# A last second layer issued in three portions, around the entry to a group of routed experts

**Trace summary.** The page is one execution under the profiler, slowest core; times in us unless marked ns, Lnnn a source line. Parts: engine busy times, 40 slices in busy tenths (PEclk is TensorE's granted clock), DMA queues, the critical chain, the costliest instruction groups (busy, mean ns, idle before and its releaser), DMA issues.

```text
span 905.2 us, 13596 instructions
## 1 busy us (share of the span) xinstructions
PE 861.1 (95%) x4892; PEld 719.3 (79%) x4892; DVE 547.8 (61%) x1083; ACT 340.8 (38%) x726; POOL 301.1 (33%) x253
## 2 busy tenths in 40 slices
PE   6799999967999999979999999999999999999998
PEld 5688888855666665747768889889898999899886
DVE  6999999999999999853562533333141422342111
ACT  5455555635665665513552512222030311122010
POOL 7886677648686779421010400000000000000000
PEclk9589999987999999969999999999999999999999
DMA  9320000042363553237292600202002200000001
GB/s 205 100 94 25 13 13 13 13 154 68 118 232 107 208 188 129 69 112 251 60 328 90 244 27 1 94 0 93 1 4 90 93 0 0 0 0 0 35 23 46
DMA packets 49394, 75.60 MB, mean 84 GB/s; under 512 B 24624, under 2 KB 24624, under 8 KB 49328
## 3 DMA queue, kind: packets, MB, share of 16 engines
q1 hardware_dynamic: 43088, 60.62, 19.9%
q0 software_dynamic: 4160, 13.63, 4.9%
q10 hardware_dynamic: 2080, 0.52, 0.3%
HBM read 63.49 MB, written 11.27 MB: 83 GB/s over the span
## 4 chain that ended last, share of the span: by engine, by line
PE 74%; POOL 11%; issue 7%; DVE 4%; ACT 2%; DMA 1%; POOLq 0%; DVEq 0%; ACTq 0%; SPq 0%
PE bank L1553 17%; PE bank L1555 17%; PE bank L1554 17%; PE bank L1728 6%; PE bank L1614 6%; POOL att L679 5%; PE bank L1602 3%; POOL att L682 3%; PE bank L1548 2%; PE bank L1584 2%; PE bank L1713 2%; POOL v_one L639 1%; DVE work L1140 1%; PE bank L1697 1%; DVE top L1145 1%
## 5 line engine op out<-in xcount | busy, mean ns | idle before, releaser
L1145 DVE MAX8 top<-work 128x8 f32<-128x576 f32 x216 | 152.5, 744 | 0.0
L679 POOL TENSOR_SCALAR att<-sc,top 128x576 f32<-128x576 f32 x70 | 120.9, 1727 | 82.4 <-DVE top L1145 82.2
L1553 PE MATMUL bank<-xT,w1h 128*128 128x384 f32 x384 | 128.7, 335 | 1.5 <-DVE w1l L1382 1.5
L1490 DVE SCALAR_TENSOR_TENSOR hT<-bank,hT 128x384 fp32r<-128x384 f32 x96 | 52.9, 557 | 126.7 <-ACT hT L1043 124.7
L1555 PE MATMUL bank<-xT,w1h 128*128 128x384 f32 x384 | 128.4, 334 | 0.0
L1554 PE MATMUL bank<-xT,w1l 128*128 128x384 f32 x384 | 128.3, 334 | 0.0
L1043 ACT ACTIVATE hT<-bank 128x384 fp32r<-128x384 f32 x96 | 46.9, 492 | 195.4 <-PE bank L1555 192.2
L1555 PE MATMUL bank<-w2l,hT 128*128 128x512 f32 x288 | 112.2, 390 | 0.0
L1554 PE MATMUL bank<-w2h,hT 128*128 128x512 f32 x288 | 112.2, 390 | 0.0
L1553 PE MATMUL bank<-w2h,hT 128*128 128x512 f32 x288 | 112.1, 389 | 0.0
L1140 DVE MATCH_REPLACE8 work<-top,work 128x576 f32<-128x576 f32 x144 | 106.5, 746 | 0.0
(11 more groups left out here) (278 smaller groups left out, 1435.1 us busy)
## 6 DMA issues: line engine op xcount, KB each, us to landing
w_raw<-in_moe_w_dram SPq DMA_DIRECT2D x92, 512.0 KB, 5.7
q_raw<-in_q_dram SPq DMA_DIRECT2D x18, 128.0 KB
v_one<-in_v_dram POOLq DMA_DIRECT2D x18, 128.0 KB, 5.0
out_dram<-x_tok SPq DMA_DIRECT2D x9, 256.0 KB, 2.0
y_dram<-zero POOLq DMA_DIRECT2D x2, 1024.0 KB, 7.2
w_early<-in_moe_w_dram SPq DMA_DIRECT2D x4, 512.0 KB
y_dram<-b_ys POOLq DMA_DIRECT2D x7, 256.0 KB, 2.8
k_raw<-in_k_dram SPq DMA_DIRECT2D x6, 256.0 KB, 4.7
```

Source lines behind the costliest of these rows:

```text
L679: nc.gpsimd.tensor_scalar(att[:, g % ATR, :], sc[:, g % RING, :], top8[:, g % RING, 3, 7:8], None, ALU.is_ge).then_inc(keep_made, 1)
L1145: nxt = nc.vector.max(out=top8[:, g % RING, i + 1, :], in_=work[:, j, :])
L1490: nc.vector.scalar_tensor_tensor(out=hTl(b)[:, f, :], in0=bank[:, HB + f % 4, 0:BW], scalar=0.0, in1=f32(hTh(b)[:, f, :]), op0=ALU.max, op ...
L1553: nc.tensor.matmul(dst, high_lhs, high_rhs, start=start, stop=False)
```

**Starting point.**

| | before |
|---|---|
| median of 3 runs | 903.29 us (903.26 to 903.63) |
| profiled execution, its own time | 906.97 us |
| its span | 905.2 us |
| mean granted TensorE clock | 0.962 |
| TensorE matmul busy | 861.1 us (95%) |
| VectorE busy | 547.8 us (61%) |
| ScalarE busy | 340.8 us (38%) |
| GpSimd busy | 301.1 us (33%) |
| TensorE busy, granted clock in 380 to 390 us | 8.38 us, 0.89 |
| the same in 390 to 400 us | 6.08 us, 0.67 |
| the same in 400 to 410 us | 9.05 us, 0.58 |
| the same in 410 to 420 us | 9.98 us, 1.00 |

**Reference program.**

```python
# attention, 2 batches x 8 heads x 576 rows x 64: only the 32 largest scores of a row stay
scores = scale * np.matmul(q, k.transpose(0, 1, 3, 2))
kth = np.partition(scores, -top_k, axis=-1)[..., -top_k:-top_k + 1]
scores = np.where(scores >= kth, scores, -1000000000.0)
x = softmax(scores) @ v                      # as rows: 1152 x 512
# routed layer: 8 experts, each row goes to one
logits = x @ w_gate + modality_bias[modality_id]
e_idx = np.argmax(logits, axis=1)
for e in range(8):
    mask = e_idx == e
    h = np.maximum(x[mask] @ w1[e], 0.0)     # 512 -> 1024
    out[mask] = gate_w[mask, None] * (h @ w2[e])   # 1024 -> 512
# dense layer: 4 experts, each row goes through all
for e in range(4):
    h = np.maximum(x @ w1b[e], 0.0)
    out2 += p[:, e:e + 1] * (h @ w2b[e])
```

**Patch.** The last second layer of group A's slot is issued in portions of two, two and four products instead of four and four, the last four behind the token sums of group B; the loads that reuse its weights follow the portions. ScalarE splits the first half of the new weights before it copies that slot's output. GpSimd waits for the position numbers only where it uses them. In slots with a new expert, VectorE makes the low half of the hidden rows before the last weight split, and the low half of the next slot's rows afterwards. Register loads of the slot count move behind the first slot's work, the fills go from eleven to three, and three waits of TensorE ahead of the dense layer are dropped, one of them placed later.

```diff
--- before.py
+++ after.py
@@ -544,11 +544,13 @@
                     sp.sem_inc(passed, 1)
                 with sp.Else():
                     sp.wait_ge(a_half_d, 1)
-                    first_down((0, 1))
+                    first_down((0,))
                 keep_x(T - 1)
                 with sp.If(guarded(sp, GA, SPREAD)):
                     sp.sem_inc(passed, 1)
                 with sp.Else():
+                    sp.wait_ge(a_half_d, 2)
+                    first_down((1,))
                     sp.wait_ge(a_d, SPREAD)
                     first_down((2, 3))
                 a_store(SPREAD - 1)
@@ -744,7 +746,7 @@
                         a_gather(s)
                         pool.sem_inc(passed, 1)
             pool.wait_ge(x_kept, 16 * T)
-            pool.wait_ge(GB.tokens_made, 2)
+            pool.wait_ge(GB.tokens_made, 1)
 
             def gather_slot(s):
                 nc.gpsimd.indirect_dma_start(b_xs_raw[:, s % 2, :], None, x_dram[0:GB.tiles * P, :], bass.IndirectOffsetOnAxis(ap=GB.tok_i[:, s:s + 1], axis=0)).then_inc(slot_loaded[s % 2], 16)
@@ -778,6 +780,7 @@
                     pool.wait_ge(slot_loaded[i], 16 * ((slots + 3 - i) // 2))
 
             slots_beyond(pool, slots, GB.tiles, slot, last_stored)
+            pool.wait_ge(GB.tokens_made, 2)
             for t in range(GB.tiles):
                 nc.gpsimd.indirect_dma_start(x_tok[:, TB + t, :], None, y_dram[0:GB.slots * P, :], bass.IndirectOffsetOnAxis(ap=GB.pos_i[:, t:t + 1], axis=0)).then_inc(gathered[TB + t], 16)
 
@@ -910,8 +913,6 @@
                     yield from clock.until(at + 6)
                     if s + 1 < SPREAD:
                         a_copy_xT(s + 1)
-                yield from clock.until(1000)
-                a_copy_y(SPREAD - 1)
 
             def split_high(kth, raw, high, loaded, done, parts=range(DC)):
 
@@ -978,12 +979,13 @@
             read_rest_of_x()
             act.wait_ge(GB.lsub_made, 3)
             nc.scalar.activation(GB.lg_b[:, :, :], GB.lg_a[:, :, :], ACT.Exp).then_inc(GB.lexp_made, 1)
-            clock.now = 1000
-            for _ in work_beside:
-                pass
             with act.If(guarded(act, GA, SPREAD)):
+                a_copy_y(SPREAD - 1)
                 a_rare_slots()
+                split_high(0, w2_raw, w2h, w2_loaded, w2_high, (0, 1))
             with act.Else():
+                split_high(0, w2_raw, w2h, w2_loaded, w2_high, (0, 1))
+                a_copy_y(SPREAD - 1)
                 act.drain().then_inc(a_ys, GA.slots - SPREAD)
 
             def xT_high_part(t):
@@ -1024,7 +1026,6 @@
                 elif s < 2 * GA.tiles:
                     xT_high_part(s - GA.tiles)
 
-            split_high(0, w2_raw, w2h, w2_loaded, w2_high, (0, 1))
             slot_xT(0)
             act.wait_ge(GB.table_made, 2)
             slots = act.value_load(GB.table_i[0:1, 0, E:E + 1], min_val=1, max_val=GB.slots)
@@ -1443,25 +1444,29 @@
                     dve.wait_ge(slot_stored[s % 2], 16 * (s // 2))
                 nc.vector.tensor_copy(b_ys[:, s % 2, :], bank[:, YB + s % 2, :]).then_inc(slot_y_copied, 1)
 
+            def slot_hT_low(s, i):
+                dve.wait_ge(slot_hT_high, 2 * s + i + 1)
+                nc.vector.tensor_tensor(b_hsTl[:, 4 * i:4 * i + 4, :], four(bank[:, HTB + i, :]),
+                                        f32(b_hsTh[:, 4 * i:4 * i + 4, :]), ALU.subtract).then_inc(slot_hT_split, 1)
+
             def slot(s):
-                if s >= 1:
+                if s == 0:
+                    split_low(0, w2_raw, w2h, w2l, w2_high, w2_split, (2,))
+                    slot_hT_low(0, 0)
+                    split_low(0, w2_raw, w2h, w2l, w2_high, w2_split, (3,))
+                else:
                     kth = dve.value_load(GB.by_slot_i[0:1, 0, s:s + 1], min_val=0, max_val=E)
                     with dve.If(dve.value_load(GB.by_slot_i[0:1, 1, s:s + 1], min_val=0, max_val=1) > 0):
                         split_low(kth, w1_raw, w1h, w1l, w1_high, w1_split)
                         copy_y(s - 1)
-                        split_low(kth, w2_raw, w2h, w2l, w2_high, w2_split)
+                        split_low(kth, w2_raw, w2h, w2l, w2_high, w2_split, (0, 1, 2))
+                        slot_hT_low(s, 0)
+                        split_low(kth, w2_raw, w2h, w2l, w2_high, w2_split, (3,))
                     with dve.Else():
                         copy_y(s - 1)
-                for i in range(2):
-                    if i == 0 and s == 0:
-                        split_low(0, w2_raw, w2h, w2l, w2_high, w2_split, (2,))
-                    dve.wait_ge(slot_hT_high, 2 * s + i + 1)
-                    nc.vector.tensor_tensor(b_hsTl[:, 4 * i:4 * i + 4, :], four(bank[:, HTB + i, :]),
-                                            f32(b_hsTh[:, 4 * i:4 * i + 4, :]), ALU.subtract).then_inc(slot_hT_split, 1)
-                    if i == 0 and s == 0:
-                        split_low(0, w2_raw, w2h, w2l, w2_high, w2_split, (3,))
-                    if i == 0:
-                        slot_xT_low(s + 1)
+                        slot_hT_low(s, 0)
+                slot_xT_low(s + 1)
+                slot_hT_low(s, 1)
                 if GA.tiles <= s < 2 * GA.tiles:
                     xT_low(s - GA.tiles)
 
@@ -1470,10 +1475,10 @@
                     dve.wait_ge(gathered[t], 16)
                     nc.vector.tensor_scalar(x_tok[:, t, :], x_tok[:, t, :], GB.gate_w[:, t - GA.tiles:t - GA.tiles + 1], None, ALU.mult).then_inc(gated, 1)
 
+            split_low(0, w2_raw, w2h, w2l, w2_high, w2_split, (0, 1))
+            slot_xT_low(0)
             slots = dve.value_load(GB.table_i[0:1, 0, E:E + 1], min_val=1, max_val=GB.slots)
             ke = dve.value_load(GB.table_i[0:1, 1, E:E + 1], min_val=1, max_val=E)
-            split_low(0, w2_raw, w2h, w2l, w2_high, w2_split, (0, 1))
-            slot_xT_low(0)
             for s in range(GB.tiles):
                 slot(s)
             def last_slot(s):
@@ -1772,11 +1777,13 @@
                     a_x(s + 1)
                     a_down(s, (4, 5, 6, 7))
                 yield from clock.until(1000)
-                a_down(SPREAD - 1, (0, 1, 2, 3))
+                a_down(SPREAD - 1, (0, 1))
                 yield from clock.until(1001)
+                a_down(SPREAD - 1, (2, 3))
+                rare = guarded(pe, GA, SPREAD)
+                yield from clock.until(1002)
                 a_down(SPREAD - 1, (4, 5, 6, 7))
-                yield from clock.until(1002)
-                with pe.If(guarded(pe, GA, SPREAD)):
+                with pe.If(rare):
                     for s in range(SPREAD, GA.slots):
                         with pe.If(guarded(pe, GA, s)):
                             a_x(s)
@@ -1907,19 +1914,15 @@
             clock.now = 1002
             for _ in work_beside:
                 pass
+            turn_slot(0)
+            fill(MB, 3)
+            slot(0)
             pe.wait_ge(GB.table_made, 2)
             slots = pe.value_load(GB.table_i[0:1, 0, E:E + 1], min_val=1, max_val=GB.slots)
             ke = pe.value_load(GB.table_i[0:1, 1, E:E + 1], min_val=1, max_val=E)
-            fill(MB, 7)
-            turn_slot(0)
-            fill(MB, 4)
-            for s in range(GB.tiles):
+            for s in range(1, GB.tiles):
                 slot(s)
             slots_beyond(pe, slots, GB.tiles, slot, None)
-
-            pe.wait_ge(slot_relu, slots * 2)
-            pe.wait_ge(slot_hT_split, slots * 2)
-            pe.wait_ge(slotT_split, slots + 1)
 
             def up_part(e, b, f):
                 if b == 0 and f == 0:
@@ -1975,6 +1978,7 @@
             pe.wait_ge(slot_y_copied, slots)
             down_part(0, 0)
             down_part(0, 1)
+            pe.wait_ge(slotT_split, slots + 1)
             for t in range(TB, 2 * TB):
                 x_transposes(t)
             down_part(0, 2)
```

**Effect.** The kernel now needs 0.62% less time.

| | before | after |
|---|---|---|
| median, first comparison (7 executions each) | 902.32 us (900.45 to 903.63) | 897.94 us (894.34 to 900.34) |
| ratio to before | | 0.9938, 95% interval 0.9919 to 0.9956 |
| median, compared again (22 and 11 executions) | 903.60 us (900.24 to 906.05) | 897.79 us (895.05 to 902.55) |
| ratio to before | | 0.9954, 95% interval 0.9936 to 0.9972 |
| profiled execution, its span | 906.97, 905.2 us | 900.34, 898.6 us |

The kernel is faster, by 5.6 us by the first ratio and by 4.2 us by the second. (The ratios are not the quotients of the medians, which differ by 4.4 and 5.8 us; the two intervals together reach from 2.5 to 7.3 us.) The forecast was a gain of 3.8 us to 899.5 us.

A forecast was written before the change was run, and what follows sets the result against it. The prediction took a chain through small steps, not a full TensorE, to bound the kernel around the change. Its terms, 1.2 + 1.9 + 0.3 + 0.7 - 0.3 = 3.8 us, gave 899.5 us, between 897.0 and 902.3.

The forecast's parts named there:

- the sums: Behind group B's routing: with two products instead of four ahead of them, the token sums start 1.8 us earlier.
- with them the gather, which takes 7.02 us: Entry to group B: the gather starts 1.8 us earlier with the token sums and still takes 7.02 us, ending the wait.
- The first term: Attention tail: two of four products leave the chain, 1.7 us, counted as 1.2 us since attention work may wait for something else.
- The clock term: Ahead of the first expert: four products behind the token sums may bring TensorE's clock back before its products, 0.3 us gained.
- Waits already met: nothing: Ahead of the second layer of experts: the dropped waits were already met, so dropping them gains nothing.
- The slots' term: Slots with a new expert: relu's low half before the last weight split takes most of 0.37 and 0.60 us holes, 0.7 us.
- The register loads: Behind the first slot: two register loads move there and lose 0.3 us.
- in the gather's shadow: Behind the token sums: four products needing 3.4 to 6.6 us fill a 3.92 us hole and replace seven fills during the gather.

**Why the prediction was right in direction and too small in size.**

**The main cause of the gain is the entry to the second group of experts**: from the last ranks to its first expert product the profiled executions took 18.42 us before and 13.80 after. Of these 4.6 us, 1.83 are the token sums, which come sooner, and 2.8 lie between the sums and the first product (11.94 us before, 9.15 after). The prediction had the sums right (1.8 us said, 1.83 measured) and held the rest nearly fixed.

**The step that failed: "with them the gather, which takes 7.02 us".** The gather's time was taken from the row as a constant. It was not one. In the kernel before, 1 MB of weights was asked for 0.93 us ahead of the gather, because that load waited for the same last products. The change puts those products behind the sums, so the load now comes after. From issue to turn the gather took 7.06 us with that load beside it and 4.58 after the change. This was shown both ways. Holding that load back in the kernel before, with three fills (products whose result is not used) ahead of the turn of the gathered rows instead of seven, gave 3.79 us and 901.32 us in all. Reading 1 MB more beside the gather in the kernel after gave 6.95 us and took the whole gain away (903.66 us), of which the gather's 2.4 us are less than half: the first two slots were also longer. In all fourteen profiled executions the gather landed 6.9 to 7.0 us after its issue where 1 MB was asked for within a microsecond of it (four), and after 3.3 to 3.8 us in eight of the other ten; the two others, 4.5 us in the kernel after and 5.2 us with all four products in the tail, show a spread that is not explained. The missed term is 2.5 us. It needs the shorter entry as well: in the kernel before the fills ahead of the turn ended 0.94 us before the gather landed, so with all seven of them a faster gather alone had no more than that to give. The Trainium skill, page "DMA: Bandwidth & Descriptors", section "Queues, rings and completion order", says that each DMA engine takes turns between the queues that have work for it, a packet at a time. The trace agrees so far: the gather, in another queue than the weights, was neither blocked nor untouched, but lasted some 3 us longer. The turns themselves no trace here shows.

**The first term, 1.2 us from two products fewer in the tail of attention, was there only where the clock held.** The chain of waits ran through those products before, but VectorE's last thresholds were close behind: with two products gone TensorE waited 1.01 us for a mask, and in four of seven profiled executions the clock then fell to half. From VectorE's last maxima to the last turn of x it took 9.17 us before and, after the change, 10.99 us where the clock fell near 378 us and 7.99 us where it held. With all four products in the tail it took 8.95 us and the kernel 897.54 us, the same as with two (897.79 us), so in the median the term was nothing. The prediction priced the wait but not what the wait does to the clock.

**The clock term was too small for the first expert.** 0.3 us was said. The late products, the four that now stand behind the sums, keep TensorE at work nearly up to the turn, the clock is back at 1.00 from 398 us instead of 0.51, and the stretches from the turn to the first product and on to slot 0's second layer are 0.55 and 0.68 us shorter: 1.2 us. In all nine profiled executions with the late products and no long hole behind them the first expert product ran at full clock; in the four without them, and in the one with 1 MB more beside the gather, where TensorE then stood idle for 4.47 us, at half. The Trainium skill, page "TensorE: Matmul & The Clock Gate", Part 1 (on the clock gate), says that half the clock is the array's default and activity lifts it. The trace agrees at the entry, where filling it lifted the clock. In the tail the same hole of 1 us let it drop in some executions and not in others, and what decides between them is open.

**"Waits already met: nothing" was wrong.** TensorE's idle time ahead of the dense layer shrank from 1.51 to 0.84 us. In the kernel before with nothing but the three waits taken out it was 0.59 us, and in the kernel after with nine met waits put in 1.70 us. That is about 0.1 us for each of the nine met waits, reached behind the last product. The three register waits of the kernel before were worth about 0.5 us in all, by four executions with them and eight without.

**The slots' term was right.** 0.7 us was said; 0.85 us was measured (slot 3 from 8.56 to 7.96, slot 4 from 8.81 to 8.56 us). In the kernel before, VectorE's new order alone gave 1.0 us in these stretches and 2.3 us in the total. That slot 4 gained only 0.25 us here is in part the spread of one execution: with VectorE's new order it took 8.24 to 8.87 us in ten profiled executions and 8.78 to 8.81 in the four without, where slot 3 took 7.94 to 7.98 and 8.56 to 8.58. That the later last split frees the raw buffer later and holds up a load was argued and not tried.

**The register loads cost nothing behind the first slot**, where 0.3 us was said: the stretches from slot 0's second layer to slot 3 are equal (31.63 and 31.60 us). And they had been in the way ahead of it: with the portions alone, branch and loads (1.64 us) and seven fills stood between the late products and the turn, the gathered rows lay ready for 3.8 us, and the kernel took 903.99 us, no gain at all. That interplay is the other thing the prediction missed: it called the late products free "in the gather's shadow", but that shadow was the slow gather's, and only the shorter entry lets a fast one count. (What the loads cost in the total is open: the kernel after with them put back ahead of the turn took 895.68 us, no more than without.)

In sum: -1.2 from the tail fell away, and 2.5 for the gather, 0.9 more for the clock, 0.5 for the waits and 0.3 for the loads came on top. That is 6.8 us by profiled stretches against 6.6 us between the two spans, and 4.2 and 5.6 us by the two ratios. The spans come from single executions, attention's own spread is 1.9 us of their difference, and what the clock does in the tail moves them by 3 us. That the forecast missed by only 0.4 to 1.8 us is partly luck: a term of 1.2 us that did not come and 4.2 us that were not in the sum pull in opposite directions.

**What to carry to other kernels.**

A DMA's duration in a trace is that of its company: before a sum takes it as fixed (here 7.0 us beside 1 MB, mostly 3.3 to 3.8 without), look at which loads are asked for just ahead of it, and whether the change moves them. Taking work off an engine on the chain pays only down to the next engine's finish, and on TensorE the hole that then opens can cost more than the work did; with four cheap products in it the kernel took 896.31 us, all executions within 1.2 us, the lowest of the three ways to fill the tail, though their intervals overlap. A portion moved later is free only if what stands behind it, branches, register loads and fills, still ends before the thing waited for.

**What the runs showed of the hardware.**

- A gather of 128 rows of 2 KB landed 6.9 to 7.0 us after its issue with 1 MB of weights asked for within a microsecond of it, in four executions, and after 3.3 to 5.2 us without, in ten, eight of them at 3.8 us or less.
- The same kernel on the same chip spread over 7.5 us (895.05 to 902.55 us) with mean granted clocks from 0.962 to 0.973. With one hole of 1.01 us in TensorE's work filled by four products, the spread was 1.2 us in six executions; with eight it was 3.1 us in six.
- Met semaphore waits on TensorE, reached behind its last product, cost about 0.1 us each (nine: 0.86 us).
